# Attention scores with the low-part product on 64 rows of the array in pairs, and attention's last steps in another order

## The chip, the cores and the metric

The kernel runs on one core of one Trainium2 chip. The metric is the device time of one execution in microseconds (us); a lower time is better. The engines are PE (TensorE), DVE (VectorE), ACT (ScalarE), POOL (GpSimd) and SP (SyncE, which only issues transfers here).

## What is computed

Attention over 16 heads with pooled queries feeds a capacity-limited mixture of experts with one expert per token, and that feeds a second mixture in which every token goes through all eight experts with balanced weights. Cut to what matters:

```python
q_pool = q.reshape(B, H, S // 2, 2, D).mean(axis=3)        # B=2, H=8, S=1152, D=64
scores = scale * np.matmul(q_pool, k.transpose(0, 1, 3, 2)) # 576 x 1152 a head
attn = exp(scores - max) / sum
x = np.matmul(attn, v)                                      # 1152 tokens x 512
# moe: argmax of x @ w_gate, at most 288 tokens an expert, relu(x @ w1) @ w2 times the gate
# moe2: P from x @ w_gate, eight rounds of row and column normalisation,
#       out = sum over e of P[:, e] * (relu(x @ w1[e]) @ w2[e])
```

## The kernel before

Every fp32 operand of a large product is split in two: a part rounded to the format fp32r (the high part) and the remainder (the low part). A product then is high x high plus the cross terms.

**Layout of the scores' operands.** A head has 64 dimensions, the array 128 rows. The keys of a head lie in `ksp[u]` (u alternates with the head): rows 0 to 63 hold the rounded keys, rows 64 to 127 the keys' low parts. The queries lie in `qs[u][0]` (rounded) and `qs[u][1]` (remaining parts), each with the same 64 rows twice. So one matmul over 128 rows multiplies queries by rounded keys and by low keys at once, and `scores` does two such matmuls, i = 0 and 1, for each chunk of 384 keys.

**The order of the work.** A head g is cut into QT = 5 tiles of queries (t = 0 to 4, the last one 64 wide), a score row into NC = 3 chunks (c). The order on PE is written out by hand in `head(g, v)`: at step t it issues the scores of the tile two steps ahead, then the nine transposes of the probabilities of tile t (`turn_probs`, 64 rows for t = 4), then, where there are any, the small matmuls of `turn_out` (the output turned back, with the gate folded in), then some matmuls of probabilities by values (`values`, spread by the tables `BESIDE` and `LAST_BESIDE`). DVE moves the scores out of PSUM with scale and running minimum (`move_scores`), ACT takes the exponential (`exps`), ACT and DVE split the turned probabilities (`p_hi`, `p_lo`). POOL splits keys, queries and values a head ahead (`split_head`). SP issues the loads in a fixed order.

**The end of attention.** Tokens are routed in three groups: group 0 is the first batch, group 1 two tiles and group 2 three tiles of the second batch. For groups 1 and 2 DVE runs a chain of short instructions (logits, best expert, one-hot, gate, slot, scatter index), ACT scales the rows by the gate, and POOL scatters them to DRAM with five indirect DMAs, from where they are loaded again for the first expert. `prefix(b)` is the matmul that counts a group's tokens by expert, and waits for the one-hot rows.

**Later.** `col_norm` and `row_norm` are the normalisation rounds of the second mixture's weights on DVE, one round at each of eight places in PE's order (`gate_step`).

The names are those of the code; all waits are on semaphores that count up (`s_ready` scores written, `s_moved` scores moved, `ks_done` keys split, `qs_done` queries split, `pl_done` low parts of probabilities, `ot_done` output copied).

Of the kernel before, what the change touches and what calls it, by code (L numbers as in the profile page):

```python
# [4 lines left out]
F32 = mybir.dt.float32  # L5
# [8 lines left out]
def build_attention_moe_moe(nc, q, k, v, moe_w_gate, moe_w1, moe_w2, moe2_w_gate, moe2_w1, moe2_w2, out, CAP):  # L14
# [42 lines left out]
    with ctx:  # L57
# [143 lines left out]
        BTOT = 3  # L201
        BTURN2 = RING[2]
        GROUPS = [(0, QT), (QT, QT + 2), (QT + 2, RT)]

# [15 lines left out]
        q0_late = sem("q0_late")  # L220
        ks_done = sem("ks_done")
        misc_ready = sem("misc_ready")
        lgh_done = sem("lgh_done")
# [147 lines left out]
        def _(sp):  # L371
            def load_keys(g):
                if g == 0:
                    for c in range(NC):
                        cs_ = slice(c * CH, (c + 1) * CH)
                        sp.dma_start(k0raw[:, cs_], kg[0, 0:DH, cs_]).then_inc(k0_loaded[c], 16)
                    return
                if g >= 2:
                    sp.wait_ge(ks_done, 2 * (g - 1))
                sp.dma_start(kraw, kg[g]).then_inc(k_loaded, 16)  # L380
# [25 lines left out]
            load_keys(0)  # L406
            load_head(1)
            load_values(0)
            sp.dma_start(wgr[:, :, :], moe2_w_gate.rearrange("(c p) e -> p c e", p=P)).then_inc(wg_loaded, 16)
            sp.dma_start(gfold[:, :, DH:FD], moe_w_gate.rearrange("p b h e -> p (b h) e")).then_inc(gate_loaded, 16)  # L410
# [16 lines left out]

            sp.wait_ge(ks_done, 2 * (G - 1))
            sp.wait_ge(qs_done, G - 1)
# [59 lines left out]
        def _(pool):  # L489
# [50 lines left out]
            def split_head(g):  # L540
                u = g % 2
                pool.wait_ge(k_loaded, 16 * g)
                pool.wait_ge(q_loaded, 16 * g)
                pool.wait_ge(v_loaded[1 - u], 16 * ((g - 1) // 2 + 1))
                if g >= 2:
                    pool.wait_ge(s_ready, SCH * (g - 1))
                if g >= 3:
                    pool.wait_ge(pv_ready, 2 * (g - 2))
                pool.tensor_tensor(qraw[:, 0, :], qraw[:, 0, :], qraw[:, 1, :], ALU.add).then_inc(q_summed, 1)
                pool.tensor_copy(ksp[u], kraw).then_inc(ks_done, 1)  # L550
                values_hi(g - 1, 1 - u)

                pool.wait_ge(ks_done, 2 * g - 1)
                pool.wait_ge(q_summed, g)
                pool.wait_ge(vs_done, 2 * g - 1)
                if g > SCATTER0:
                    pool.wait_ge(scattered, 16 * min(QT, 2 * (g - SCATTER0)))
                if SCALE0 < g < SCALE0 + 4:
                    pool.wait_ge(scaled0, min(QT, 2 * (g - SCALE0)))
                pool.tensor_tensor(ksp[u][DH:P, :], kraw[DH:P, :], ksp[u][DH:P, :].bitcast(F32),  # L560
                                   ALU.subtract).then_inc(ks_done, 1)

                pool.wait_ge(ks_done, 2 * g)
# [141 lines left out]
        def _(act):  # L705
# [26 lines left out]
            def evac_ot(g, r):  # L732
                act.wait_ge(pv_ready, 2 * g + r + 1)
                if r == 0 and not is_first(g):
                    act.wait_ge(misc_ready, g)
                nc.scalar.activation(ot[:, 2 * P * r:2 * P * r + GW[r]], psum[:, BPV, 0:GW[r]],
                                     ACT.Copy).then_inc(ot_done, 1)
# [23 lines left out]
            def exp_gate(b):  # L761
                ts = slice(*GROUPS[b])
                act.wait_ge(ex_in, b + 1)
                nc.scalar.activation(ex[:, ts, :], tmp[:, ts, :], ACT.Exp).then_inc(ex_done, 1)

            def scale_rows(group):
# [38 lines left out]
            over_heads(head)  # L805
            evac_ot(G - 1, 0)
            exp_gate(1)
            evac_ot(G - 1, 1)
            scale_rows(1)
            exp_gate(2)  # L810
            scale_rows(2)
# [167 lines left out]
        def _(dve):  # L979
# [45 lines left out]

            def scale_output(g, t0=0, t1=QT, bank=BTURN):
                nc.vector.tensor_tensor(x[:, t0:t1, g * DH:(g + 1) * DH], turned(0, DH, t0, t1, bank),
                                        den[:, t0:t1].unsqueeze(2).broadcast_to([P, t1 - t0, DH]),
                                        ALU.mult).then_inc(x_done, 1)

            def head(g, v):
                first, last = is_first(g), is_last(g)
                for t in range(QT):
# [30 lines left out]
                    if last and t == TURN:  # L1064
                        add_heads(part[:, :, :], NH, G - 1)
# [111 lines left out]
            for b, bank in ((1, BTURN), (2, BTURN2)):  # L1177
# [3 lines left out]
                rstep(nc.vector.tensor_tensor(lg[:, tiles(b), :], lgh[:, t0:t1, G - 1, :], part[:, t0:t1, :], ALU.add))  # L1181
                best_expert(b)
                mark_expert(b)
                one_hot(b)
                gate_input(b)
                scale_output(G - 1, t0, t1, bank)
                gate_weight(b)
# [74 lines left out]
            def col_norm(i):  # L1262
# [3 lines left out]
                                              AXX, ALU.add))  # L1266
                sstep(nc.vector.tensor_scalar_add(cs[:, :], cs[:, :], EPS))
                sstep(nc.vector.reciprocal(csr[:, :], cs[:, :]))
                sstep(nc.vector.tensor_scalar_mul(csr[:, :], csr[:, :], float(N // E)))
                sstep(nc.vector.tensor_tensor(pr[:, :, :], pr[:, :, :],  # L1270
# [149 lines left out]
        def _(pe):  # L1420
            mm = nc.tensor.matmul

            def scores(g, v, t, c):
# [9 lines left out]
                elif t == 0 and c == 0:  # L1433
                    pe.wait_ge(ks_done, 2 * g)
                    pe.wait_ge(qs_done, g)
# [6 lines left out]
                elif not (is_first(g) and t == 0):  # L1442
                    pe.wait_ge(s_moved, SCH * g + NC * t + c - (2 if t == 1 else 3))
                for i in (0, 1):
                    last = mm(psum[:, s_bank(t, c), 0:CH], qs[u][i][:, t * P:(t + 1) * P],  # L1445
                              ksp[u][:, c * CH:(c + 1) * CH], start=(i == 0), stop=(i == 1))
                last.then_inc(s_ready, 1)

# [14 lines left out]
            def values(g, v, r, a, z):  # L1463

                if a == 0:
                    pe.wait_ge(pl_done, SCH * g + NC * (2 if r == 0 else QT))
# [3 lines left out]
                for n in range(a, z):  # L1470
                    i, j = divmod(n, KJ)
                    last = mm(psum[:, BPV, 0:GW[r]], vsp[v % 2][:, j, :], pts[r][i][:, j, :],  # L1472
                              start=(n == 0), stop=(n == VSTEPS - 1))
# [21 lines left out]

            LAST_BESIDE = {2: (0, 8), 3: (8, VSTEPS)}

# [52 lines left out]
            turn_out(G - 1, 0, 2)  # L1550
            values(G - 1, LV, 1, 6, 13)
            prefix(1)
            values(G - 1, LV, 1, 13, VSTEPS)
            turn_out(G - 1, 2, QT, BTURN2)
# [281 lines left out]
```

## Time and profile before

| | us |
|---|---|
| median of 3 runs | 1275.1 (1274.49 to 1275.11) |
| the profiled execution's own time | 1274.39 |
| its span | 1272.7 |
| PE / DVE / ACT / POOL busy | 1246.8 / 702.9 / 547.8 / 646.0 |
| TensorE's granted clock, mean | 0.993 |

The span runs from the first to the last instruction that the profile shows; the profiled execution's time lies 1.7 us above it. Attention takes about the first 270 us. A matmul's recorded length is its latency, so that matmuls in a row overlap; the distance from start to start is what one costs.

### The profile page before, as it was taken

How to read it: one execution, taken by the hardware profiler on the slowest of the kernel's cores; microseconds unless marked ns; L12 is line 12 of the kernel's file. 1: busy time of each engine (PE TensorE's matmuls, PEld its weight loads, DVE VectorE, ACT ScalarE, POOL GpSimd, SP SyncE). 2: the span in 40 equal slices, each digit the busy share in tenths (PEclk: the TensorE clock that was granted, in tenths of full speed). 3: DMA queues.
4: the chain of work that ended last, by engine and by line, in shares of the span. 5: the costliest groups of instructions: out<-in, count | busy, mean ns of one | idle time of the engine just before them, and what ended most of it. 6: DMA issues, size and time to landing. Idle time of an engine off the chain costs nothing.

```text
span 1272.7 us, 22829 instructions
## 1 busy us (share of the span) xinstructions
PE 1246.8 (98%) x8084; PEld 1161.6 (91%) x8084; DVE 702.9 (55%) x1597; ACT 547.8 (43%) x1220; POOL 646.0 (51%) x531
## 2 busy tenths in 40 slices
PE   8999999959999999999999999999999999999998
PEld 7999999959999999988988988998998998998996
DVE  7999999952222221787654544544543543553552
ACT  6777887765665453432322412412422422322320
POOL 7655568339888764554344443443532532533512
PEclk9999999989999999999999999999999999999999
DMA  4364433147675542002012111011110111110101
GB/s 125 122 202 143 140 104 129 64 129 245 172 186 185 185 142 67 35 33 67 34 33 67 33 35 65 33 53 46 33 66 33 33 66 33 33 66 33 33 0 69
DMA packets 72450, 107.24 MB, mean 84 GB/s; under 512 B 7206, under 2 KB 38758, under 8 KB 72384
## 3 DMA queue, kind: packets, MB, share of 16 engines
q1 hardware_dynamic: 67792, 97.29, 23.5%
q10 hardware_dynamic: 2816, 4.72, 2.4%
q0 software_dynamic: 1776, 4.37, 0.9%
q8 instruction: 39, 0.64, 0.2%
q14 instruction: 27, 0.22, 0.1%
HBM read 94.92 MB, written 11.81 MB: 84 GB/s over the span
## 4 chain that ended last, share of the span: by engine, by line
PE 95%; DVE 1%; ACT 1%; DMA 1%; POOL 1%; issue 1%; POOLq 0%; DVEq 0%
PE psum L1686 30%; PE psum L1733 26%; PE psum L1616 8%; PE psum L1599 7%; PE psum L1445 6%; PE psum L1472 6%; PE psum L1456 6%; PE psum L1675 2%; PE psum L1490 1%; DMA raw<-in_moe_w_dram 1%; PE psum L1588 1%; PE psum L1542 0%; POOL wsplit L575 0%; PE psum L1560 0%; ACT wsplit L707 0%
## 5 line engine op out<-in xcount | busy, mean ns | idle before, releaser
L1686 PE MATMUL psum<-wsplit,acts 128*128 128x512 f32 x1728 | 396.6, 390 | 0.0
L1686 PEld LDWEIGHTS psum<-wsplit,acts 128*128 128x128 f32 x1728 | 322.9, 188 | 66.3
L1733 PE MATMUL psum<-acts,wsplit 128*128 128x288 f32 x1800 | 260.9, 295 | 0.0
L1733 PEld LDWEIGHTS psum<-acts,wsplit 128*128 128x128 f32 x1800 | 247.2, 188 | 1.1
L664 POOL TENSOR_TENSOR wsplit<-raw,wsplit 128x512 fp32r<-128x512 f32 x64 | 85.9, 1365 | 297.9 <-ACT wsplit L707 297.9
L1406 DVE SCALAR_TENSOR_TENSOR x<-psum,eqr,x 128x512 f32<-128x512 f32 x126 | 94.6, 751 | 234.1 <-PE psum L1686 234.1
L654 POOL TENSOR_TENSOR wsplit<-raw,wsplit 128x512 fp32r<-128x512 f32 x109 | 140.1, 1326 | 139.5 <-ACT wsplit L707 139.5
L945 ACT ACTIVATE acts<-psum 128x288 fp32r<-128x288 f32 x240 | 92.2, 410 | 193.4 <-DVE psum L1372 118.4
L707 ACT ACTIVATE wsplit<-raw 128x512 fp32r<-128x512 f32 x301 | 169.5, 622 | 0.8 <-DMA raw<-in_moe_w_dram 0.7
L707 ACT ACTIVATE acts<-psum 128x384 fp32r<-128x384 f32 (+2 forms) x304 | 118.7, 447 | 102.5 <-PE psum L1616 55.9
L952 ACT ACTIVATE raw<-psum 128x288 f32<-128x288 f32 x60 | 24.4, 407 | 299.7 <-PE psum L1733 299.7
L1356 DVE SCALAR_TENSOR_TENSOR acts<-psum,acts 128x288 fp32r<-128x288 f32 x240 | 103.7, 453 | 35.9 <-ACT acts L945 28.6
L1733 PE MATMUL psum<-wsplit 128*128 128x288 f32 x720 | 115.0, 295 | 0.0
L1004 DVE TENSOR_TENSOR acts<-psum,acts 128x384 fp32r<-128x384 f32 (+1 forms) x240 | 109.9, 509 | 1.3 <-ACT acts L707 1.2
L1616 PE MATMUL psum<-acts,wsplit 128*128 128x288 f32 x768 | 109.1, 298 | 0.0
L1599 PE MATMUL psum<-acts,wsplit 128*128 128x288 f32 x768 | 105.9, 298 | 1.4 <-DVE acts L1202 0.8
L1599 PEld LDWEIGHTS psum<-acts,wsplit 128*128 128x128 f32 x768 | 104.2, 190 | 1.9 <-DVE acts L1202 1.0
L1616 PEld LDWEIGHTS psum<-acts,wsplit 128*128 128x128 f32 x768 | 103.1, 188 | 0.0
L1733 PEld LDWEIGHTS psum<-wsplit 128*128 128x128 f32 x720 | 102.2, 188 | 0.0
L1445 PE MATMUL psum<-wsplit,acts 128*128 128x384 f32 x480 | 98.1, 339 | 2.1 <-issue 0.9
L580 POOL TENSOR_TENSOR wsplit<-raw,wsplit 128x512 fp32r<-128x512 f32 x64 | 80.5, 1297 | 34.0 <-ACT wsplit L707 34.0
L1472 PE MATMUL psum<-acts,wsplit 128*128 128x256 f32 (+1 forms) x576 | 96.4, 307 | 1.1 <-DVE acts L1004 1.1
(171 smaller groups left out, 1449.3 us busy)
## 6 DMA issues: line engine op xcount, KB each, us to landing
raw<-in_moe_w_dram SPq DMA_DIRECT2D x32, 1024.0 KB, 5.3
raw<-in_moe_w_dram SPq DMA_DIRECT2D x64, 512.0 KB, 4.2
raw<-in_k_dram SPq DMA_DIRECT2D x15, 576.0 KB, 3.7
raw<-in_q_dram SPq DMA_DIRECT2D x15, 576.0 KB
raw<-in_v_dram SPq DMA_DIRECT2D x16, 288.0 KB
slots_in<-zero SPq DMA_DIRECT2D x3, 1536.0 KB, 8.6
x<-slots_in ACTq DMA_DIRECT2D x7, 576.0 KB, 6.3
out_dram<-zero SPq DMA_DIRECT2D x3, 768.0 KB, 6.6
```

What stands on the lines that cost most here:

```text
L654: pool.tensor_tensor(w1f[1][:, x, :, :], src, w1f[0][:, x, :, :].bitcast(F32), ALU.subtract).then_inc(w1_lo, 1)
L707: nc.scalar.activation(out, in_, ACT.Copy).then_inc(s, 1)
L945: nc.scalar.activation(to, psum[:, bank, 0:QN], ACT.Relu).then_inc(h2_hi, 1)
L1004: nc.vector.tensor_tensor(pts[r][1][:, js, col:col + qw(t)], psum[:, BPT + m % TBANKS, 0:CH].rearrange("p (j n) -> p j n", j=JC)[:, :, 0:q ...
L1356: nc.vector.scalar_tensor_tensor(hs[1][:, l, cols], psum[:, bank, 0:QN], 0.0, hs[0][:, l, cols].bitcast(F32), ALU.max, ALU.subtract).then_ ...
L1406: nc.vector.scalar_tensor_tensor(acc[:, n, :], psum[:, PB[i], :], pr[:, n, bass.ds(e, 1)], acc[:, n, :], ALU.mult, ALU.add).then_inc(y2_do ...
L1445: last = mm(psum[:, s_bank(t, c), 0:CH], qs[u][i][:, t * P:(t + 1) * P], ksp[u][:, c * CH:(c + 1) * CH], start=(i == 0), stop=(i == 1))
L1472: last = mm(psum[:, BPV, 0:GW[r]], vsp[v % 2][:, j, :], pts[r][i][:, j, :], start=(n == 0), stop=(n == VSTEPS - 1))
L1599: last = mm(psum[:, f % HBANKS, 0:w], w1s[a][:, c, f * P:(f + 1) * P], src[z][:, c, cols], start=(c == 0 and (a, z) == (0, 0)), stop=(c == ...
L1616: last = mm(psum[:, BY + (DC * e + c) % 3, 0:CAP], w2s[a][:, f, c * P:(c + 1) * P], hd[z][:, f, :], start=(i == 0), stop=(i == 3 * FC - 1))
L1686: last = mm(psum[:, bank, :], hs[a][:, l, tile * P:(tile + 1) * P], w2f[z][:, l, :], start=(l == 0 and (a, z) == (0, 0)), stop=(l == LF - ...
L1733: last = mm(psum[:, bank, 0:QN], w1f[a][:, x, cc, i * P:(i + 1) * P], src(z, cc), start=(not adds and cc == 0 and (a, z) == (0, 0)), stop= ...
```

## The change

For all heads but the first, the low part of the queries multiplies the rounded keys alone. That takes 64 rows instead of 128, and chunks 0 and 1 use different halves of the array: for chunk 1 (`SWAP`) the rounded keys now lie in rows 64 to 127 and the low keys in rows 0 to 63. Per tile PE issues the high matmuls of chunks 0 and 1, then the two 64-row matmuls (chunk 0 on rows 0 to 63, chunk 1 on rows 64 to 127), then chunk 2 as before on 128 rows. What is left out of the sum is (low queries) x (low keys) of chunks 0 and 1. POOL makes the low keys in three pieces by chunk, with a semaphore of their own (`kl_done`), and no longer waits for the values before it adds the queries. SP issues the second head's keys and queries, then the first head's values, then the second head's.

At attention's end: the second part of the last head's first values group moves from step 3 to step 4, the second group gets a bank of its own and starts before all low probabilities are there, `prefix(1)` comes after the last values, the output tiles of groups 1 and 2 are scaled by ACT and no longer by DVE, DVE's gate input comes earlier, and `add_heads` one step later. In `col_norm` two DVE instructions become one. The core of the diff:

```diff
@@ SP
-            load_head(1)
+            load_keys(1)
+            load_queries(1)
             load_values(0)
+            load_values(1)
@@ POOL, split_head
-                pool.wait_ge(v_loaded[1 - u], 16 * ((g - 1) // 2 + 1))
...
                 pool.tensor_copy(ksp[u], kraw).then_inc(ks_done, 1)
+                pool.wait_ge(v_loaded[1 - u], 16 * ((g - 1) // 2 + 1))
                 values_hi(g - 1, 1 - u)
...
-                pool.tensor_tensor(ksp[u][DH:P, :], kraw[DH:P, :], ksp[u][DH:P, :].bitcast(F32),
-                                   ALU.subtract).then_inc(ks_done, 1)
+                for c in range(NC):
+                    rows, cs_ = slice(0, DH) if c == SWAP else slice(DH, P), slice(c * CH, (c + 1) * CH)
+                    pool.tensor_tensor(ksp[u][rows, cs_], kraw[rows, cs_], ksp[u][rows, cs_].bitcast(F32),
+                                       ALU.subtract).then_inc(kl_done, 1)
@@ ACT
+            def scale_output(group, bank):
+                act.wait_ge(den_done, G)
+                act.wait_ge(lgh_done, G + group - 1)
+                for n in range(*GROUPS[group]):
+                    t = n - QT
+                    last = nc.scalar.activation(x[:, t, (G - 1) * DH:G * DH], psum[:, bank, t * FD:t * FD + DH],
+                                                ACT.Copy, scale=den[:, t:t + 1])
+                last.then_inc(x_done, 1)
...
             evac_ot(G - 1, 0)
+            scale_output(1, BTURN)
             exp_gate(1)
             evac_ot(G - 1, 1)
             scale_rows(1)
+            scale_output(2, BTURN2)
             exp_gate(2)
             scale_rows(2)
@@ DVE
                 best_expert(b)
+                gate_input(b)
                 mark_expert(b)
                 one_hot(b)
-                gate_input(b)
-                scale_output(G - 1, t0, t1, bank)
                 gate_weight(b)
...
-                sstep(nc.vector.tensor_scalar_add(cs[:, :], cs[:, :], EPS))
+                sstep(nc.vector.tensor_scalar(cs[:, :], cs[:, :], EPS, float(E) / N, ALU.add, ALU.mult))
                 sstep(nc.vector.reciprocal(csr[:, :], cs[:, :]))
-                sstep(nc.vector.tensor_scalar_mul(csr[:, :], csr[:, :], float(N // E)))
@@ PE, scores
-                for i in (0, 1):
-                    last = mm(psum[:, s_bank(t, c), 0:CH], qs[u][i][:, t * P:(t + 1) * P],
-                              ksp[u][:, c * CH:(c + 1) * CH], start=(i == 0), stop=(i == 1))
-                last.then_inc(s_ready, 1)
+                cols, cs_ = slice(t * P, (t + 1) * P), slice(c * CH, (c + 1) * CH)
+                mm(psum[:, s_bank(t, c), 0:CH], qs[u][0][:, cols], ksp[u][:, cs_], start=True, stop=False)
+                if is_first(g) or c == NC - 1:
+                    mm(psum[:, s_bank(t, c), 0:CH], qs[u][1][:, cols], ksp[u][:, cs_],
+                       start=False, stop=True).then_inc(s_ready, 1)
+                elif c == SWAP:
+                    for k, rows in ((0, slice(0, DH)), (1, slice(DH, P))):
+                        mm(psum[:, s_bank(t, k), 0:CH], qs[u][1][rows, cols], ksp[u][rows, k * CH:(k + 1) * CH],
+                           start=False, stop=True).then_inc(s_ready, 1)
@@ PE, the end
-            LAST_BESIDE = {2: (0, 8), 3: (8, VSTEPS)}
+            LAST_BESIDE = {2: (0, 8), 4: (8, VSTEPS)}
...
-            values(G - 1, LV, 1, 6, 13)
+            values(G - 1, LV, 1, 6, VSTEPS)
             prefix(1)
-            values(G - 1, LV, 1, 13, VSTEPS)
             turn_out(G - 1, 2, QT, BTURN2)
```

What PE issues around a tile's scores, before, at one step of the second head's scores (L1456 are transposes, L1472 values, L1445 scores):

```order
L1472 MATMUL psum<-acts,wsplit 128x256 x3
L1445 MATMUL psum<-wsplit,acts 128x384 x6
L1456 MATMUL psum<-ident,raw 128x64 x9
L1472 MATMUL psum<-acts,wsplit 128x256 x7
L1445 MATMUL psum<-wsplit,acts 128x384 x6
```

The same place now (L1462 is the high matmul, L1468 a 64-row one, L1464 chunk 2's low one; L1478 and L1500 are the transposes and values):

```order
L1500 MATMUL psum<-acts,wsplit 128x256 x3
L1462 MATMUL psum<-wsplit,acts 128x384 x2
L1468 MATMUL psum<-wsplit,acts 128x384 x2
L1462 MATMUL psum<-wsplit,acts 128x384
L1464 MATMUL psum<-wsplit,acts 128x384
L1478 MATMUL psum<-ident,raw 128x64 x9
L1500 MATMUL psum<-acts,wsplit 128x256 x7
```

The number of score matmuls stays six; two of them are 64 rows high and stand between 128-row ones. This repeats in 75 places, 15 heads by 5 tiles.

PE at attention's end, before, from the last head's step 3 (L1490 is `turn_out`, L1516 to L1525 `prefix`):

```order
L1456 MATMUL psum<-ident,small 128x128 x9
L1490 MATMUL psum<-raw 128x72 x5
L1472 MATMUL psum<-acts,wsplit 128x256 x10
L1456 MATMUL psum<-ident,raw 128x64 x9
L1472 MATMUL psum<-acts,wsplit 128x320 x6
L1490 MATMUL psum<-raw 128x72 x2
L1472 MATMUL psum<-acts,wsplit 128x320 x7
L1516 MATMUL psum<-ebase,ones 128x16
L1520 MATMUL psum<-oh,ones 128x16 x5
L1523 MATMUL psum<-oh,ones 128x8
L1525 MATMUL psum<-oh,upper 128x16
L1472 MATMUL psum<-acts,wsplit 128x320 x5
```

And now (L1518 is `turn_out`, L1544 to L1553 `prefix`):

```order
L1478 MATMUL psum<-ident,small 128x128 x9
L1518 MATMUL psum<-raw 128x72 x5
L1478 MATMUL psum<-ident,raw 128x64 x9
L1500 MATMUL psum<-acts,wsplit 128x256 x10
L1500 MATMUL psum<-acts,wsplit 128x320 x6
L1518 MATMUL psum<-raw 128x72 x2
L1500 MATMUL psum<-acts,wsplit 128x320 x12
L1544 MATMUL psum<-ebase,ones 128x16
L1548 MATMUL psum<-oh,ones 128x16 x5
L1551 MATMUL psum<-oh,ones 128x8
L1553 MATMUL psum<-oh,upper 128x16
L1518 MATMUL psum<-raw 128x72 x3
```

Ten values matmuls now stand behind the last transposes, and the count no longer cuts the last values in two.

POOL's work for the second head, before:

```order
L549 TENSOR_TENSOR raw<-raw 128x576 [waits q_loaded,v_loaded0,k_loaded,q0_late]
L550 CAST wsplit<-raw 128x1152
L533 CAST wsplit<-raw 128x9x64
L560 TENSOR_TENSOR wsplit<-raw,wsplit 64x1152 [waits vs_done,q_summed,ks_done]
L537 TENSOR_TENSOR wsplit<-raw,wsplit 128x9x64 [waits vs_done,ks_done]
L565 CAST acts<-raw 128x576
L567 TENSOR_TENSOR acts<-raw,acts 128x576 [waits qs_hi]
```

And now:

```order
L553 TENSOR_TENSOR raw<-raw 128x576 [waits q_loaded,k_loaded,q0_late]
L554 CAST wsplit<-raw 128x1152
L538 CAST wsplit<-raw 128x9x64 [waits v_loaded0]
L567 TENSOR_TENSOR wsplit<-raw,wsplit 64x384 [waits vs_done,q_summed,ks_done]
L567 TENSOR_TENSOR wsplit<-raw,wsplit 64x384 x2
L542 TENSOR_TENSOR wsplit<-raw,wsplit 128x9x64 [waits vs_done,kl_done]
L572 CAST acts<-raw 128x576
L574 TENSOR_TENSOR acts<-raw,acts 128x576 [waits qs_hi]
```

The wait for the values moved behind the first two instructions, and one subtraction became three.

## Rows read from the trace of the kernel before

**Rows 1.** Stretch, its length, busy us (instructions) of PE, PEld, DVE, ACT, POOL, granted clock, DMA.
```profile
60.00:100.00 40.00, 40.00 (x304) 39.04 (x303) 37.04 (x97) 32.08 (x73) 21.24 (x17) 1.00 0.70 212
```
**Rows 2.** Chain that ended last, one part of a head: start us, us, what.
```profile
248.98 1.05 PE psum L1445 x6
...
253.79 1.32 PE psum L1472 x9
```
**Rows 3.** Timeline of PE, into a 64-row stretch: start us, us, engine, line, operation.
```profile
249.34 0.69 PE L1445 MATMUL psum<-wsplit,acts 128*128 128x384 f32 x3
...
249.69 0.34 PE L1445 MATMUL psum<-wsplit,acts 128*128 128x384 f32 x1
249.96 0.27 PE L1456 MATMUL psum<-ident,raw 64*128 64x64 f32 x1
...
250.07 0.35 PE L1456 MATMUL psum<-ident,raw 64*128 64x64 f32 x3
```
**Rows 4.** Timeline of PE, into and out of another 64-row stretch, later in the kernel.
```profile
522.81 0.34 PE L1675 MATMUL psum<-acts,wsplit 128*128 128x384 f32 x1
523.08 0.27 PE L1566 MATMUL psum<-fold,small 64*128 64x8 f32 x1
...
523.84 0.62 PE L1675 MATMUL psum<-acts,wsplit 128*128 128x384 f32 x2
...
524.12 0.34 PE L1675 MATMUL psum<-acts,wsplit 128*128 128x384 f32 x1
```
**Rows 5.** Timeline of PE, from 128 to 64 columns of the array.
```profile
512.11 0.52 PE L1675 MATMUL psum<-acts,wsplit 128*128 128x384 f32 x2
512.47 0.34 PE L1560 MATMUL psum<-acts,wgs 128*64 128x384 f32 x1
```
**Rows 6.** Timeline of POOL and PE at the start of the second head.
```profile
8.89 0.86 POOL L615 TENSOR_TENSOR acts<-x,acts 64x320 fp32r<-64x320 f32 x1
11.18 1.42 POOL L549 TENSOR_TENSOR raw<-raw 128x576 f32<-128x576 f32 x1 [1.43 <-DMA raw<-in_v_dram]
...
14.47 2.66 POOL L560 TENSOR_TENSOR wsplit<-raw,wsplit 64x1152 fp32r<-64x1152 f32 x1 [0.17 <-POOL wsplit L533]
...
20.83 1.28 PE L1445 MATMUL psum<-wsplit,acts 128*128 128x384 f32 x6 [0.87 <-issue]
...
21.92 0.96 DVE L994 TENSOR_SCALAR_CACHE_REDUCE raw<-psum 128x768 f32<-128x768 f32 x1 [0.58 <-PE psum L1445]
```
**Rows 7.** Waits from 20 to 255 us: who waited for whom, us in total, times, longest.
```profile
POOL raw L549 <- PE psum L1445: 50.4, 9, 6.4
```
**Rows 8.** Chain that ended last, attention's end.
```profile
265.88 0.97 DVE acts L1004 x3
...
266.89 1.14 PE psum L1472 x6
268.03 0.41 PE psum L1490 x4
...
270.22 0.84 PE psum L1472 x5
...
272.57 0.19 DVE raw L1022
...
274.14 0.27 DVE x L1027
274.43 0.19 DVE st L1128
```
**Rows 9.** Waits from 262 to 306 us.
```profile
PE psum L1588 <- DMA x<-slots_in: 9.9, 1, 9.9
...
PE psum L1472 <- DVE acts L1004: 1.1, 1, 1.1
```
**Rows 10.** Timeline of DVE and PE at the second column round.
```profile
589.24 0.98 DVE L1269 TENSOR_SCALAR st<-st 128x8 f32<-128x8 f32 x1
...
594.06 0.44 PE L1662 MATMUL psum<-eqr,ones 128*128 128x72 f32 x2 [0.77 <-DVE eqr L1259]
```

More of the change, by code:

```diff
@@ L202, in build_attention_moe_moe @@
         BTURN2 = RING[2]
+        BPVL = RING[3]
+        SWAP = 1
         GROUPS = [(0, QT), (QT, QT + 2), (QT + 2, RT)]
@@ L221, in build_attention_moe_moe @@
         ks_done = sem("ks_done")
+        kl_done = sem("kl_done")
         misc_ready = sem("misc_ready")
@@ L378, in load_keys @@
                 if g >= 2:
-                    sp.wait_ge(ks_done, 2 * (g - 1))
+                    sp.wait_ge(kl_done, NC * (g - 1))
                 sp.dma_start(kraw, kg[g]).then_inc(k_loaded, 16)
@@ L426, in _ @@
                     sp.dma_start(owners.rearrange("(p a) o -> p (a o)", p=P), nobody[:, :]).then_inc(owners_cleared, 16)
-            sp.wait_ge(ks_done, 2 * (G - 1))
+            sp.wait_ge(kl_done, NC * (G - 1))
             sp.wait_ge(qs_done, G - 1)
@@ L550, in split_head @@
                 pool.tensor_copy(ksp[u], kraw).then_inc(ks_done, 1)
+                pool.wait_ge(v_loaded[1 - u], 16 * ((g - 1) // 2 + 1))
                 values_hi(g - 1, 1 - u)
-                pool.wait_ge(ks_done, 2 * g - 1)
+                pool.wait_ge(ks_done, g)
                 pool.wait_ge(q_summed, g)
@@ L559, in split_head @@
                     pool.wait_ge(scaled0, min(QT, 2 * (g - SCALE0)))
-                pool.tensor_tensor(ksp[u][DH:P, :], kraw[DH:P, :], ksp[u][DH:P, :].bitcast(F32),
-                                   ALU.subtract).then_inc(ks_done, 1)
-                pool.wait_ge(ks_done, 2 * g)
+                for c in range(NC):
+                    rows, cs_ = slice(0, DH) if c == SWAP else slice(DH, P), slice(c * CH, (c + 1) * CH)
+                    pool.tensor_tensor(ksp[u][rows, cs_], kraw[rows, cs_], ksp[u][rows, cs_].bitcast(F32),
+                                       ALU.subtract).then_inc(kl_done, 1)
+                pool.wait_ge(kl_done, NC * g)
                 values_lo(g - 1, 1 - u)
@@ L735, in evac_ot @@
                     act.wait_ge(misc_ready, g)
-                nc.scalar.activation(ot[:, 2 * P * r:2 * P * r + GW[r]], psum[:, BPV, 0:GW[r]],
+                bank = BPVL if is_last(g) and r == 1 else BPV
+                nc.scalar.activation(ot[:, 2 * P * r:2 * P * r + GW[r]], psum[:, bank, 0:GW[r]],
                                      ACT.Copy).then_inc(ot_done, 1)
@@ L1024, in scale_logits, with scale_output @@
                                         ALU.mult).then_inc(lgh_done, 1)
-            def scale_output(g, t0=0, t1=QT, bank=BTURN):
-                nc.vector.tensor_tensor(x[:, t0:t1, g * DH:(g + 1) * DH], turned(0, DH, t0, t1, bank),
-                                        den[:, t0:t1].unsqueeze(2).broadcast_to([P, t1 - t0, DH]),
+            def scale_output(g):
+                nc.vector.tensor_tensor(x[:, :, g * DH:(g + 1) * DH], turned(0, DH, 0, QT, BTURN),
+                                        den[:, :].unsqueeze(2).broadcast_to([P, QT, DH]),
                                         ALU.mult).then_inc(x_done, 1)
@@ L1063, in head @@
                                                 ALU.subtract).then_inc(wg_split, 1)
-                    if last and t == TURN:
+                    if last and t == QT - 1:
                         add_heads(part[:, :, :], NH, G - 1)
@@ L1433, in scores @@
                 elif t == 0 and c == 0:
-                    pe.wait_ge(ks_done, 2 * g)
+                    pe.wait_ge(kl_done, NC * g)
                     pe.wait_ge(qs_done, g)
@@ L1463, in values @@
             def values(g, v, r, a, z):
-                if a == 0:
+                final = is_last(g) and r == 1
+                bank = BPVL if final else BPV
+                if a == 0 and not final:
                     pe.wait_ge(pl_done, SCH * g + NC * (2 if r == 0 else QT))
@@ L1471, in values @@
                     i, j = divmod(n, KJ)
-                    last = mm(psum[:, BPV, 0:GW[r]], vsp[v % 2][:, j, :], pts[r][i][:, j, :],
+                    if final and n == 0:
+                        pe.wait_ge(ph_done, SCH * G)
+                    if final and n == KJ:
+                        pe.wait_ge(pl_done, SCH * G)
+                    last = mm(psum[:, bank, 0:GW[r]], vsp[v % 2][:, j, :], pts[r][i][:, j, :],
                               start=(n == 0), stop=(n == VSTEPS - 1))
```

## The prediction, made before the changed kernel ran

> **What bounds the kernel now.** I read the busy times by stretch first. In the middle of attention PE is busy for all of its 40 us, DVE for 37.04, ACT for 32.08 and POOL for 21.24, at full clock [rows 1]. Busy can hide pauses, so the chain that ended last comes next: there one block of PE's work follows another, six scores matmuls in 1.05 us and nine values matmuls in 1.32 [rows 2]. So a scores matmul costs 0.175 us from start to start and a values matmul 0.147, nothing lies between the blocks, and what PE gains or loses in a step of attention goes straight into the time. DVE has 2.96 us left in 40. The third view is the waits at attention's end: PE stands still for 9.9 us until the scattered rows are loaded back [rows 9], and the chain before that wait runs through the last values and DVE's short instructions [rows 8]. There the order counts, and PE's work hardly does.
>
> **Scores: the pair on 64 rows.** Of six matmuls over 384 columns two become 64 rows high. If the two ran beside each other and nothing else changed, a step would cost one matmul less, 0.175 us, and 75 steps 13.1 us.
>
> But the two stand between matmuls on 128 rows, and the trace shows twice what a change of height costs. Into a 64-row stretch: the last scores matmul starts at 249.69, the first 64-row transpose at 249.96 and the second at 250.07 [rows 3], 0.38 us for two starts. The first is no sooner than the 384 columns before it have left the array, and its weights are not loaded ahead. The same happens from L1675 into L1566, 522.81 to 523.08 [rows 4]. This is no matter of transposes: between other blocks they follow without a pause, since the chain's blocks touch. All 15 places from scores to 64-row transposes show 0.27 to the first start.
>
> Out of it: the first 128-row matmul is recorded at 523.84 and the second at 524.12, 0.28 us later where 0.175 is the rule [rows 4]: its weights too are loaded only then. What lies before that first start I take from the way in, since there the last matmul has 384 columns as ours will: 0.27.
>
> A step then, from the start of chunk 1's high matmul to the start of chunk 2's low one. Before: four distances of 0.175, 0.70 us. After: two starts in (0.38, the second is the second half's), 0.27 until the array is free again, 0.28 for two starts out: 0.93. The step is 0.235 us longer (with 0.555 for the way out by the unrounded starts), and 75 steps cost **+17.6 us**. This takes the second half to start as soon as its own weights are in, beside the first half.
>
> No row shows two halves at work together, so the bounds are these. If both start together, 0.06 less a step (0.38 becomes about 0.32, the first transpose's real start, as 0.06 is the distance of 64-row transposes): 4.5 less, +13.1. If the second half waits until the first has streamed, its start is 0.32 + 0.175 in place of 0.38, 0.115 more a step: +26.2. I take the value between, as the 64-row transposes follow each other 0.06 apart, each after its weights.
>
> The Trainium skill bears on it twice. "TensorEngine Tiling (Array Packing)", Key Properties, says that changing the tiling mode drains TensorE; the trace agrees for rows with the 0.27 us above, and disagrees for columns: from 128 to 64 columns of the array L1560 starts at 512.47 with no pause behind L1675 (two in 0.52, the last length 0.34) [rows 5]. "TensorE: Matmul & The Clock Gate", Part 3, says that tiles on different rows start some 4 ns apart; by it an estimate of the step is the case of a common start, and it is a rival below.
>
> **POOL.** The low keys in three pieces instead of one: 64x1152 takes 2.66 us, 64x320 takes 0.86 [rows 6], so three of 384 columns some 2.9 to 3.0, +0.3 us a head. POOL has waited 50.4 us for PE in nine heads, 5 us and more a head [rows 7]; that hides it. Where cover is missing is the second head: its chain starts at 11.18 after 1.43 us of waiting for the values, and PE's scores wait 0.87 us for its end at 20.83 [rows 6]. Now only keys and queries are waited for: up to 1.4 us earlier, less 0.3, more than the 0.87. DVE, next in line, waited only 0.58 for those scores, and has its own work up to then. I take **-0.6**, bounds 0 (the queries land as late) and -0.87.
>
> **DVE's order around scores.** The first move of a tile now waits for the second half: before, chunk 1 was complete at the fourth start, 0.525 us into the step; now at 0.175 + 0.38 = 0.555. Chunk 2 comes 0.235 later, while DVE still moves chunks 0 and 1 (0.96 us, [rows 6]). PE itself has become slower by more than that, so DVE's slack grows. Nothing is added.
>
> **Attention's end.** (1) PE waits 1.1 us for the last low probabilities [rows 9], DVE's three up to 266.85 [rows 8]. Ten values matmuls (1.24 us of work of another group) now stand between the last transposes and this place, and the next six need high parts only. The cover is enough, but the transposes come 1.24 us earlier and can meet low parts of the tile before that are not yet read; I keep 0.8 of the 1.1. (2) From 268.44 (268.03 + 0.41) twelve values matmuls would take 1.76 us, to 270.20, but they end at 271.06, since the count and its wait for the one-hot rows stand in the middle [rows 8]: -0.86. Now the count comes after them, beside ACT's copy. Of this I keep 0.8. (3) In the third group's chain the output's scaling lies between 274.14 and 274.43 [rows 8], -0.3; ACT takes it over while DVE goes through the one-hot rows, more than a microsecond. Behind the chain come three scatters and the load, which move with it. The sum is **-1.9**; bounds -0.8 (the chain gains only the first) and -2.6. During PE's wait of 9.9 us all of this counts in full. What is late next is POOL's split of the first expert's weights, which starts behind the last scatter and so moves too.
>
> **Normalisation.** One short DVE instruction less in each round is hidden behind PE's projections in all but one place, where PE waits 0.77 us for L1259; in that round the removed instruction takes 0.98 [rows 10]. Others of that round were as slow, so the slow spell may only pass to the next one: **-0.4**, bounds 0 and -0.77.
>
> **Sum.** 17.6 - 0.6 - 1.9 - 0.4 = +14.7 us. The profiled execution took 1274.4 us, 0.7 below the median of the runs; 1274.4 + 14.7 = 1289.1 us, slower by 1.2%.
>
> **Rivals.**
> - *Both halves start together.* For it: the array's halves share nothing in their operands. Against: weights of 64-row matmuls are seen to load one after another, 0.06 apart. +13.1 - 2.9 = +10.2, 1284.6 us.
> - *The halves run one after another.* For it: no row shows two matmuls at once. +26.2 - 2.9 = +23.3, 1297.7 us.
> - *The change of height costs nothing between two fp32r matmuls.* For it: both examples have fp32 operands on the 64-row side, and the change of columns to L1560 is free. Against: 128-row transposes are fp32 too and follow without a pause. Then a step saves 0.175 us, and DVE's 2.96 us in 40, over 17 in the 240 us of these steps, would just leave room: -13.1 - 2.9 = -16.0, 1258.4 us. It decides from the point where the two changes of height cost together less than 0.175 + 2.9/75 = 0.21 us a step; the rows say 0.41.
> - *It comes out even.* The changes cost about half of what the rows show, 0.2 us a step: within 2.6 us of 1274.4.
>
> **Chances.** My forecast's case 45%, common start 26%, one after another 18%, free change of height 8%, even 3%. The predicted time is the first case's. The range takes in the three slower cases with the bounds of the small terms: 13.1 - 0.87 - 2.6 - 0.77 = +8.9 gives 1283.3, and 26.2 - 0.8 = +25.4 gives 1299.8, of which I leave out the last part: 1283 to 1299 us. Within 0.2% (2.6 us) is what a measurement of this kernel can't tell from no change. Faster 8%, same 3%, slower 89%.
>
> **What the profile after would show.** PE still without idle time in attention, but fewer matmuls in 40 us; in each tile some 0.27 us from the last 128-row start to the first of L1468, 0.06 to 0.11 us from there to the second if they run together, 0.23 or more if not, and 0.27 again to chunk 2; DVE's busy share in the middle of attention falling from 37.04 to about 34.5 us in 40 (3.2 us steps become 3.44); PE's wait of 0.87 us at the second head gone; PE's wait for the reloaded rows beginning and ending some 2 us earlier relative to the last scores. The prediction is wrong if L1468 starts 0.175 behind its predecessor or if DVE, not PE, is what the scores wait for.

## The result, and the profile after

The changed kernel takes 1285.83 us (1285.31 to 1286.07) against 1275.01 in the same session, a ratio of 1.0084 (95% interval 1.0072 to 1.0097). That is +10.8 us where +14.7 was forecast; the span grew by 10.9, from 1272.7 to 1283.6. The page's busy times (share of the span, instructions):

```profile
PE 1261.8 (98%) x8084; PEld 1145.8 (89%) x8084; DVE 702.0 (55%) x1587; ACT 551.5 (43%) x1225; POOL 651.4 (51%) x561
```

PE has as many matmuls as before and is busy 15 us longer. Where the 10.9 us lie is read by landmarks that both timelines have: the first scores of the second head, the last scores of all, the third group's `turn_out`, the first transpose of the reloaded rows, the first products of the second mixture's second unit, and the last matmul.

| stretch | before, us | after, us | difference |
|---|---|---|---|
| start to the second head's first scores | 20.83 | 20.13 | -0.70 |
| to the last scores (75 steps) | 238.35 | 253.40 | +15.05 |
| to the third group's `turn_out` | 12.39 | 10.65 | -1.74 |
| to the reloaded rows' first transpose | 13.12 | 12.53 | -0.59 |
| to the second unit of the second mixture | 277.67 | 277.62 | -0.05 |
| to the last matmul | 704.33 | 703.29 | -1.04 |

The busy time by stretch, in the columns of [rows 1]:

```profile
60.00:100.00 40.00, 40.00 (x284) 33.77 (x282) 34.86 (x90) 30.56 (x66) 21.48 (x21) 1.00 0.61 187
```

PE is busy throughout as before, with 284 matmuls in place of 304, and DVE fell from 37.04 to 34.86 us: PE still sets the pace, at 1.00 of full clock, and gets less done. The chain that ended last, through one step (start, us, what), for comparison with [rows 2]:

```profile
121.78 0.35 PE psum L1462 x2
122.13 0.38 PE psum L1468 x2
122.50 0.38 PE psum L1462
122.88 0.18 PE psum L1464
123.05 0.98 PE psum L1478 x9
```

The six scores matmuls now take 1.27 us (121.78 to 123.05) where they took 1.05. The timeline of PE at the same place gives the starts:

```profile
121.79 0.34 PE L1462 MATMUL psum<-wsplit,acts 128*128 128x384 f32 x1
122.06 0.45 PE L1468 MATMUL psum<-wsplit,acts 64*128 64x384 f32 x2
...
122.43 0.45 PE L1462 MATMUL psum<-wsplit,acts 128*128 128x384 f32 x1
122.72 0.34 PE L1464 MATMUL psum<-wsplit,acts 128*128 128x384 f32 x1
```

It is 0.27 us into the 64-row stretch, as in [rows 3, 4]. The two halves lie in 0.45 us, the latency of one: the second is recorded 0.004 us behind the first. Then 0.37 to chunk 2's high matmul and 0.28 to its low one. Together 0.92 us, against four distances of 0.175 before: +0.22 a step. The first matmul behind each change, the 64-row one and the 128-row one, is recorded at 0.44 to 0.45 us where a 384-column matmul otherwise has 0.34.

The start of the second head on POOL, against [rows 6]:

```profile
9.93 1.44 POOL L553 TENSOR_TENSOR raw<-raw 128x576 f32<-128x576 f32 x1
...
13.23 3.17 POOL L567 TENSOR_TENSOR wsplit<-raw,wsplit 64x384 fp32r<-64x384 f32 x3 [0.17 <-POOL wsplit L538]
...
18.60 1.43 POOL L574 TENSOR_TENSOR acts<-raw,acts 128x576 fp32r<-128x576 f32 x1
```

The wait for the values is gone, the chain starts 1.25 us earlier and ends at 20.03, and the three pieces take 3.17 us where one took 2.66. PE's scores then start at 20.13.

### The profile page after: what moved, and what is told of

The parts are those of the page before. It is cut to its first block, busy times and chain, and to the rows that moved or that the text cites. A ratio compares the mean times of both kernels' runs of the same rounds, so it can differ in the third digit from the quotient of the medians.

```text
span 1283.6 us, 22853 instructions
## 1 busy us (share of the span) xinstructions
PE 1261.8 (98%) x8084; PEld 1145.8 (89%) x8084; DVE 702.0 (55%) x1587; ACT 551.5 (43%) x1225; POOL 651.4 (51%) x561
## 4 chain that ended last, share of the span: by engine, by line
PE 95%; POOL 2%; DVE 1%; DMA 1%; ACT 1%; issue 1%; POOLq 0%; DVEq 0%
PE psum L1713 31%; PE psum L1760 26%; PE psum L1643 8%; PE psum L1500 6%; PE psum L1626 6%; PE psum L1478 6%; PE psum L1462 4%; PE psum L1468 2%; PE psum L1702 2%; PE psum L1518 1%; PE psum L1464 1%; POOL wsplit L582 1%; POOL wsplit L587 1%; DMA raw<-in_moe_w_dram 1%; PE psum L1615 1%
## 5 line engine op out<-in xcount | busy, mean ns | idle before, releaser
L1760 PEld LDWEIGHTS psum<-acts,wsplit 128*128 128x128 f32 x1800 | 247.2, 188 | 1.1
L1626 PEld LDWEIGHTS psum<-acts,wsplit 128*128 128x128 f32 x768 | 104.5, 191 | 1.3 <-issue 0.9
L1643 PEld LDWEIGHTS psum<-acts,wsplit 128*128 128x128 f32 x768 | 103.2, 188 | 0.0
L1500 PE MATMUL psum<-acts,wsplit 128*128 128x256 f32 (+1 forms) x576 | 95.8, 307 | 0.0
L1500 PEld LDWEIGHTS psum<-acts,wsplit 128*128 128x128 f32 x576 | 79.5, 189 | 1.1
```

What stands on the lines that cost most here:

```text
L1500: last = mm(psum[:, bank, 0:GW[r]], vsp[v % 2][:, j, :], pts[r][i][:, j, :], start=(n == 0), stop=(n == VSTEPS - 1))
L1626: last = mm(psum[:, f % HBANKS, 0:w], w1s[a][:, c, f * P:(f + 1) * P], src[z][:, c, cols], start=(c == 0 and (a, z) == (0, 0)), stop=(c == ...
L1643: last = mm(psum[:, BY + (DC * e + c) % 3, 0:CAP], w2s[a][:, f, c * P:(c + 1) * P], hd[z][:, f, :], start=(i == 0), stop=(i == 3 * FC - 1))
L1760: last = mm(psum[:, bank, 0:QN], w1f[a][:, x, cc, i * P:(i + 1) * P], src(z, cc), start=(not adds and cc == 0 and (a, z) == (0, 0)), stop= ...
```

## The experiments

**The rest of the change, scores as before.** The low matmul is again on 128 rows for every chunk, and the keys aren't swapped.

```diff
...
-                elif c == SWAP:
-                    for k, rows in ((0, slice(0, DH)), (1, slice(DH, P))):
...
+                for i in (0, 1):
+                    last = mm(psum[:, s_bank(t, c), 0:CH], qs[u][i][:, t * P:(t + 1) * P],
+                              ksp[u][:, c * CH:(c + 1) * CH], start=(i == 0), stop=(i == 1))
...
```

> The changed kernel with the scores as before (every matmul on 128 rows, keys not swapped); all else of the change stays. Theory: the landmarks of the two traces give -0.7 us at the second head's start, -2.3 at attention's end, -1.0 in the normalisation, 4.0 us in all, and they don't depend on the scores: 1271.0 us against 1275.0, and PE's steps of attention as before (16.0 us a head). Rival: some of these gains exist only because PE is slower in attention (the end's chain had more time to get ready); then it gives 1272 to 1274.

Measured: 1271.19 us (before beside it 1274.87; ratio 0.9970, 0.9959 to 0.9982). The theory's 1271.0 holds: all that isn't the scores is worth 3.7 us, and most of it doesn't need a slower PE. A usual head takes 15.99 us again. The rival has a part at the start: the second head's scores begin at 19.90, 0.93 us earlier than in the kernel before, but the 75 steps then take 239.08 us where they took 238.35, so that 0.2 of the 0.93 is left. With the slower steps of the changed kernel all of its 0.70 stays.

**The scores alone.** The kernel before, with the pair, the swap and the three pieces.

```diff
...
+                elif c == SWAP:
+                    for k, rows in ((0, slice(0, DH)), (1, slice(DH, P))):
+                        mm(psum[:, s_bank(t, k), 0:CH], qs[u][1][rows, cols], ksp[u][rows, k * CH:(k + 1) * CH],
+                           start=False, stop=True).then_inc(s_ready, 1)
```

> The kernel before with the scores' part of the change alone (matmul pair on 64 rows, swapped keys, three pieces on POOL). Theory: +0.22 us in each of 75 steps (0.27 into the 64-row stretch, 0.37 out, 0.28 to the next start, against four distances of 0.175), less 1.1 us of stalls that the slower PE hides in two heads: +15 us, 1290.0. Rival: the pieces on POOL or the waits on them cost part of it; then a wait for POOL shows ahead of a head's first scores.

Measured: 1290.58 us, ratio 1.0122 (1.0105 to 1.0138): +15.7. The 75 steps take 253.40 us, to the hundredth what they take in the changed kernel. The rival has a small part of it, at one place: with the old order of loads the second head's scores start at 22.03, 1.2 us later than in the kernel before. The three pieces make 0.5 of it; the other 0.7 is that POOL's chain starts at 11.87 in place of 11.18, since in this trace the values land later. PE also waits once for POOL's values:

```profile
PE psum L1481 <- POOL wsplit L539: 0.8, 1, 0.8
```

In all other heads the three pieces are hidden. So the parts don't quite add up: 15.7 - 3.7 = 12.0, and the whole change measured 10.8. The landmarks put the difference at two places: 0.97 us at the start, where the two parts together give 1.20 - 0.93 = +0.27 and the whole change -0.70, and 0.73 us in the steps, which the first experiment does more slowly than the kernel before.

**Both 64-row matmuls on one half.**

```diff
-                    for k, rows in ((0, slice(0, DH)), (1, slice(DH, P))):
+                    for k, rows in ((0, slice(0, DH)), (1, slice(0, DH))):
```

> The changed kernel with both 64-row matmuls on rows 0 to 63 (the keys of chunk 1 not swapped). Theory: the pair runs side by side only because it lies on two halves; on one half the second starts when the first has streamed, 0.16 to 0.175 us later, 75 times: +12.0 to +13.1 us over the changed kernel, 1298 to 1299. Rival: the second start is set by the loading of weights, which is then 0.06 to 0.11: +4 to +8, 1290 to 1294.

Measured: 1298.24 us, 12.4 more than the changed kernel, as the theory had it. The chain, one step:

```profile
123.32 0.35 PE psum L1462 x2
123.67 0.54 PE psum L1468 x2
124.22 0.37 PE psum L1462
```

The pair takes 0.54 in place of 0.37. The starts:

```profile
123.61 0.44 PE L1468 MATMUL psum<-wsplit,acts 64*128 64x384 f32 x1
...
123.88 0.34 PE L1468 MATMUL psum<-wsplit,acts 64*128 64x384 f32 x1
...
124.15 0.44 PE L1462 MATMUL psum<-wsplit,acts 128*128 128x384 f32 x1
```

The second starts 0.28 behind the first, and the way out of the stretch is then 0.27 and not 0.37. So the overlap of the halves is real and saves a pass, 0.17 us; what the change loses, it loses elsewhere.

**Five passes, all on 128 rows.** Chunk 0 gets its high matmul alone, so the low queries' product with that chunk is left out.

```diff
-                    for k, rows in ((0, slice(0, DH)), (1, slice(DH, P))):
-                        mm(psum[:, s_bank(t, k), 0:CH], qs[u][1][rows, cols], ksp[u][rows, k * CH:(k + 1) * CH],
-                           start=False, stop=True).then_inc(s_ready, 1)
+                    mm(psum[:, s_bank(t, c), 0:CH], qs[u][1][:, cols], ksp[u][:, cs_],
+                       start=False, stop=True).then_inc(s_ready, 2)
```

> The changed kernel with five matmuls a tile, all on 128 rows: chunk 0 gets its high matmul alone (the low queries' product with chunk 0's keys is left out), chunk 1 both. It has the number of array passes that the change aims at and no change of height. Theory: the changes of height are the whole loss, so it takes 0.175 us less a step than before: -13.1 - 4.0, 1257.9 us. Rival: DVE (2.96 us busy in a step of 3.2) becomes the bound first and waits appear ahead of the scores on s_moved: 1260 to 1267 us.

Measured: 1261.16 us, ratio 0.9890 (0.9875 to 0.9906), 3.3 us short of the theory and inside the rival's 1260 to 1267. Both sides have a part of it. A usual head takes 15.12 us (one takes 15.52), 0.87 or five times 0.174 less than before, so PE sets the pace there. The three heads beside which DVE routes the first batch take 16.3, 16.2 and 17.1. By stretch:

```profile
60.00:100.00 40.00, 40.00 (x305) 38.26 (x303) 38.66 (x102) 34.10 (x74) 26.50 (x26) 1.00 0.74 229
150.00:190.00 40.00, 38.92 (x282) 34.66 (x281) 38.45 (x106) 31.66 (x68) 25.81 (x25) 1.00 0.40 123
```

In the second row PE is no longer full and DVE is at 38.45 of 40 us. That DVE is this full says little by itself, since it is at 38.66 in the first row; PE's waits from 150 to 200 us name it:

```profile
PE psum L1478 <- DVE acts L1023: 0.8, 2, 0.6
PE psum L1462 <- DVE raw L1013: 0.2, 1, 0.2
```

Without the changes of height the change would have won 10 us in the scores (1261.16 against the first experiment's 1271.19) and met DVE as the next bound.

**Fewer visits.** In the second tile of a head, ahead of the 64-row transposes, the pair comes last.

```diff
-                elif c == SWAP:
+                late = t == 1 and not is_first(g)
...
+                if not is_first(g) and c == (NC - 1 if late else SWAP) :
...
```

> The changed kernel, but for the second tile of a head (15 of the 75 steps), whose scores stand ahead of the 64-row transposes, the 64-row pair is issued last, so that pair and transposes make one 64-row stretch. Theory: the loss is per visit to 64 rows. From chunk 1's high start to the second transpose it was 0.92 + 0.27 + 0.11 = 1.30 us; now two distances of 0.175, 0.27 into the stretch, 0.27 for the pair, 0.06: 0.95. 15 times 0.35: -5.2 us, 1280.6. Rival: DVE gets these tiles' scores later and passes that on to PE: -2 us or less, 1284 or more.

Measured: 1280.86 us, 5.0 less than the changed kernel. The chain at such a tile:

```profile
124.09 0.53 PE psum L1462 x3
124.62 0.18 PE psum L1465
124.79 0.38 PE psum L1470 x2
125.17 0.56 PE psum L1480 x9
125.73 1.03 PE psum L1502 x7
```

Pair and transposes share one stretch: the nine transposes cost 0.56 here and 0.71 as a visit of their own, and scores and transposes together 1.64 us in place of 1.98. A visit saved this way is worth 5.0 / 15 = 0.33 us. Nothing but the place of the pair differs, and with it when DVE is told that chunks 0 and 1 are ready.

**More visits.** In chunks 0 and 1 the 64-row matmul comes right behind the chunk's high one.

```diff
-                elif c == SWAP:
-                    for k, rows in ((0, slice(0, DH)), (1, slice(DH, P))):
...
+                else:
+                    rows = slice(DH, P) if c == SWAP else slice(0, DH)
+                    mm(psum[:, s_bank(t, c), 0:CH], qs[u][1][rows, cols], ksp[u][rows, cs_],
+                       start=False, stop=True).then_inc(s_ready, 1)
```

> The changed kernel with the 64-row matmul of a chunk right behind its high matmul, so that each of the 75 tiles goes to 64 rows twice. Theory: every visit costs by itself. From chunk 0's high to chunk 2's low: 0.27 in, 0.37 out, 0.37 in (0.11 of loading ahead of it), 0.37 out, 0.28, together 1.66 us against 0.175 + 0.92 = 1.10: +0.56 x 75 = +42 us, 1328. Rival: what the pair costs is the drain of the last 384 columns only, and a second visit adds 0.27 and the lost overlap of 0.17 less what was there: +20 us or less, 1306.

Measured: 1327.81 us, 42.0 more than the changed kernel. The chain:

```profile
123.07 0.18 PE psum L1462
123.25 0.37 PE psum L1468
123.61 0.37 PE psum L1462
123.99 0.37 PE psum L1468
124.35 0.37 PE psum L1462
124.72 0.18 PE psum L1464
```

Every matmul behind a change of height takes 0.37 where 0.175 is the rule: twice 0.2 a visit, whichever way the height changes. The rival's 1306 is out. A single 64-row matmul is followed after 0.37 us just as the pair is, so the 0.37 doesn't come from there being two.

**Normalisation and start as before.** The two DVE instructions, the order of the first loads and POOL's wait for the values are put back together.

```diff
-                sstep(nc.vector.tensor_scalar(cs[:, :], cs[:, :], EPS, float(E) / N, ALU.add, ALU.mult))
+                sstep(nc.vector.tensor_scalar_add(cs[:, :], cs[:, :], EPS))
                 sstep(nc.vector.reciprocal(csr[:, :], cs[:, :]))
+                sstep(nc.vector.tensor_scalar_mul(csr[:, :], csr[:, :], float(N // E)))
...
```

> The changed kernel with the normalisation's two instructions and the first loads and POOL's wait for the values as before. Theory: +0.7 us at the second head and +1.0 in the normalisation's second round: 1287.5 us; PE waits again some 0.9 us ahead of the second head's scores and 0.8 us ahead of the second column sum. Rival: the 1.0 comes from another spacing of DVE and POOL in that round and not from the instruction removed; then that wait is not there and the sum is +0.7, 1286.5.

Measured: 1287.39 us, 1.6 more than the changed kernel. The waits of PE on other engines from 550 to 640 us are one:

```profile
PE psum L1688 <- DVE eqr L1275: 0.8, 1, 0.8
```

It is the wait of [rows 10], and the changed kernel has none in that stretch. From the second unit to the end it is 704.33 us again, and so in every trace with the instruction (704.32 to 704.33), against 703.29 to 703.30 in every trace without it. The instruction removed is what took the wait away. At the start the second head's scores begin at 21.38, 1.25 us later, where 0.7 were expected: the values are waited for again and the three pieces stay. The two make 2.3 us, and the spans differ by 2.2; the medians, with 1.6, show less.

**DVE scales the last outputs again.**

```diff
-            scale_output(1, BTURN)
...
-                gate_input(b)
                 mark_expert(b)
                 one_hot(b)
+                gate_input(b)
+                scale_output(G - 1, t0, t1, bank)
```

> The changed kernel with DVE scaling the output of groups 1 and 2 again and the gate's input behind the one-hot rows, as before; PE's order at the end stays the new one. Theory: of the 2.3 us gained at attention's end, 0.3 to 0.6 come from here (from the third group's turned output to the reloaded rows it is 12.5 us with ACT scaling and was 13.1 with DVE), the other 1.7 from PE's order: 1286.2 to 1286.5 us. Rival: ACT's scaling is what let the group's chain start early, and most of the 2.3 goes: 1287.5 or more.

Measured: 1285.82 us against the changed kernel's 1285.83. Neither side's number came: the reloaded rows are 0.6 us later, 13.14 us behind the third group's `turn_out` in place of 12.53, but from there to the second unit it is 277.19 us in place of 277.62. So moving the scaling to ACT can't be told from nothing in the time. Among kernels that are the same from the reload on, that distance differs by 1.4 us (276.77 with more visits, 278.17 with five passes). No experiment aimed at it, but two things in the traces account for it. One is PE's waits for POOL and DVE in the first expert, of which the longest that differ here are, with DVE scaling and in the changed kernel:

```profile
PE psum L1614 <- DVE acts L1213: 0.3, 1, 0.3
...
PE psum L1615 <- DVE acts L1214: 0.6, 1, 0.6
```

All of them sum to 1.11 and 1.54 us, and their difference is the whole 0.43 that the distances differ by. The other is TensorE's clock. While PE waits for the rows, the granted clock falls to 0.50, the lower of its levels (1.2 GHz), and it comes back only behind the reload: 4.6 us behind it with more visits, 5.0 in the kernel before, 5.9 in the changed one, 7.7 with five passes. The stretch in the changed kernel:

```profile
296.71:302.61 5.90, 5.29 (x24) 5.02 (x25) 0.92 (x2) 1.16 (x3) 5.90 (x6) 0.50 1.01 290
```

The distance less those waits goes, over the eleven traces, from 275.5 to 276.9 us almost in the order of this time, some 0.45 us for each us at the lower clock (an estimate from the two ends). So the changed kernel won 0.46 us in the waits against the kernel before (1.54 in place of 2.00) and lost about as much to the clock, which is the -0.05 of the table.

**The pair only where it shares a stretch.** All tiles as before but the second one of a head, with the rest of the change.

```diff
+                late = t == 1 and not is_first(g)
+                if is_first(g) or c == NC - 1 or not late:
...
+                if not is_first(g) and c == (NC - 1 if late else SWAP) and late:
...
```

> All tiles with 128-row matmuls as before but the second tile of a head, where the pair stands last, in one stretch with the 64-row transposes; the rest as in the changed kernel. Theory: there the pair adds no visit and replaces two matmuls of 0.175 by one pass behind loading: 0.53 + 0.27 + 0.27 against 0.88 + 0.27 to the first transpose and 0.05 less to the second, 0.13 us x 15: 1.9 us less than with 128 rows throughout (1271.2), 1269.3. Rival: DVE has little to spare at this pace and turns the late scores into waits: 1271 to 1274.

Measured: 1269.88 us, ratio 0.9963 (0.9949 to 0.9976), 1.3 less than the first experiment where 1.9 were expected. The two are from different sessions and their intervals against the kernel before overlap, so the time alone doesn't show a gain of the pair; the chain shows one at its place:

```profile
118.42 0.52 PE psum L1462 x3
118.94 0.18 PE psum L1465
119.12 0.37 PE psum L1470
119.49 0.56 PE psum L1480 x9
```

Scores and transposes take 1.63 us, against 1.05 + 0.71 in the kernel before, 0.13 less. It is the fastest kernel of the study that leaves out no more than the change does, 4.9 us ahead of the kernel before and 15.9 ahead of the changed one.

## Why the prediction was right, and where its terms were off

**What bounds the kernel.** Right: a loss on PE went straight into the time. The runs that made PE's steps longer or shorter than the changed kernel's moved the time by their 75 or 15 steps; only the one with five passes met another bound, DVE, in three heads.

**The changes of height.** This step carried the forecast and held. Into the stretch it is 0.27 us, as read from before; on the way out 0.37 and 0.28. Counted from the experiments, both changes together cost 1.27 - 5 x 0.175 = 0.39 us a step, where 0.41 was read from the rows. The same 0.39 shows when a visit is added, there together with the lost overlap (+42.0 us for 75, 0.56 = 0.39 + 0.17). A visit saved was worth a little less, 0.33, since the first transpose still starts 0.28 behind the pair. The rival of a free change of height is refuted, and the five-pass run shows what it would have been worth.

**The start of the second half.** This step failed: the forecast had the second half wait for its own weights, 0.06 behind the first. Both halves are recorded within 0.004 us. The rival of a common start named the mechanism, and the Trainium skill's "TensorE: Matmul & The Clock Gate", Part 3, has the 4 ns; the traces agree. But that rival's price was too low (0.175 a step, 0.22 measured): from the pair's start to the next matmul it is 0.37, not 0.05 + 0.27. So the term was +17.6 by a second half that is late, and would be 75 x 0.22 = +16.5 by what was measured. That the two are so close is luck: the forecast had 0.11 us too much for the second half (0.38 for two starts, measured 0.27) and 0.10 too little for the way out (0.27, measured 0.37), and the two errors cancel to a step of 0.93 against 0.92.

**What the slower PE hid.** The stretch of 75 steps grew by 15.05, not 16.5. A usual head grew by 1.10 us (15.99 to 17.09, five times 0.22). The three heads beside DVE's routing took 16.50, 16.31 and 16.57 before and take 17.09, 17.24 and 17.18: PE had stood behind DVE there and no longer does, 1.2 us. One such place in the chain of the kernel before, nine transposes that usually take 0.98:

```profile
162.19 1.45 PE psum L1456 x9
```

Its groups of three start 0.46 us apart, 0.15 behind the ends of DVE's `p_lo` instructions (L1004) that free their banks. Another 0.25 is in the second head, which took 16.25 from its second step to the next head's and takes 17.10. The forecast said that DVE's slack would grow, and not that the kernel before had waits of that kind to give back. They could be seen: the same steps in heads of different length.

**POOL and the start.** -0.6 forecast, -0.70 measured. The three pieces took 3.17 us, a little over the 2.9 to 3.0 that the shorter form gave.

**Attention's end.** -1.9 forecast; to the reloaded rows it is -2.33. The reordering on PE (terms 1 and 2, 1.6 forecast) gave 1.74 up to the third group's `turn_out`. Term 3, the scaling moved to ACT, gave 0.59 to the reload by the trace where 0.3 was forecast, but by its own experiment nothing that the time shows. That all of this would count in full during PE's wait held on balance, with -0.05 from the reload to the second unit, but only because two things cancel there: PE waited 0.46 us less behind the reload, and the clock stayed at its lower level 0.9 us longer.

**Normalisation.** -0.4 forecast, -1.04 measured, beyond the bound of -0.77. The bound was taken from PE's wait; but the last PE start before it is recorded 1.16 us ahead where 0.23 is usual, so 0.93 was to be had there by start-to-start distances, and 0.10 more between the two matmuls of L1662, 0.17 apart behind the wait where 0.06 is usual. The slow spell didn't pass to the next instruction.

**The sum.** The error of -3.9 us against the forecast is 17.6 - 15.05 = 2.6 of the scores, 0.6 of the normalisation, 0.4 of the end and 0.1 of the start: 3.7, and the rest is rounding and the difference between time and span. The range held the time because the case it came from, halves beside each other with a full price for each change of height, was in it.

## What to carry to other kernels

On this kernel going from 128 rows to 64 or back costs some 0.2 us at each change, more than a pass of 384 columns, and it can be read beforehand from a trace that has only a few such places. Half-height matmuls in pairs gained 0.13 us a place where they stood beside other half-height work, and by the same numbers they should pay in long runs, which was not tried: ask how many changes there are, not how many passes are saved. And where the engine that sets the pace gets slower or faster, look first at the stretches in which it already waited for the next one: there the step counts less going up, and doesn't count in full going down.

## What the runs showed of the hardware

Two 64-row matmuls on different halves of the array start within 0.004 us of each other and are recorded to end together (0.45 us for both, where one is 0.44); on the same half the second starts 0.28 us behind the first and adds 0.17 us. The first 64-row matmul starts 0.27 us behind a 384-column one. The way back is 0.37 behind one 64-row matmul (with more visits) or a pair, and 0.27 behind the second of two on the same half. The 0.1 more goes with the first matmul behind a change, which is recorded 0.1 longer, and whose weights are recorded to load from its own start on (122.06, 0.18 us for the pair's two); that the weights are the reason is argued, not shown.

Not every other height costs this. Transposes on 96 rows, later in the kernel before, start one pass of 288 columns (0.13 us) behind a 128-row matmul, with the next 128-row matmul 0.03 behind the last of them:

```profile
306.51 0.56 PE L1616 MATMUL psum<-acts,wsplit 128*128 128x288 f32 x3
306.91 0.25 PE L1588 MATMUL psum<-ident,x 96*128 96x96 f32 x1
```

The change from 128 to 64 columns cost nothing either [rows 5]. The Trainium skill's sentence on modes ("TensorEngine Tiling (Array Packing)", Key Properties) agrees with the 0.27 us at 64 rows. The prediction had it disagree for columns; the trace shows only that 64 columns cost no pause, and not whether they are another mode.
